# Low parts of a weight piece in one operation, another opening order, and taps moved away from bank changes

## The diff under test

Pieces of product one's weights from the fourth on are loaded by three DMAs instead of one: in the high 64 partitions the two blocks of 128 columns of each 256 are swapped ("turned"). So the low parts that a piece needs, 256 columns of all rows and 128 of the rest, lie side by side and are made in one operation of 384 columns; TensorE reads the swapped blocks in their new place. In the opening the fourth piece is prepared ahead of the first gate, the first gate is made whole on the ordinary path, the first output weights are prepared in period 1, and in the opening's periods a piece's output weights come ahead of bank and tap work instead of behind it. The taps of chunks 4, 8, 12 and of chunks 5, 9, 13 lie in other periods, a first tap of chunk 1 goes to ScalarE, GpSimd's first work waits for the twelfth unit, and ScalarE makes one copy at the very end.

```diff
@@ -65,20 +65,22 @@
     def tap_period(c, grp, k):
         i = grp * NTAP + k
         if c == 1:
-            return [1, 1, 2, 2, 3, 3, 4, 4, 5, 5, 5, 5, 5, 5][i]
+            return [1, 2, 2, 3, 3, 4, 4, 4, 5, 5, 5, 5, 5, 5][i]
         if c % GROUP == 0:
-            return NPAIR * (stage_of(c, 0) - GROUP + i // 4) + (0, 1, 6, 7)[i % 4]
+            return NPAIR * (stage_of(c, 0) - GROUP) + [4, 5, 6, 7, 8, 12, 13, 14, 15, 16, 20, 21, 22, 24][i]
+        if c % GROUP == 1:
+            return NPAIR * (stage_of(c, 0) - 1) + [-2, -1, -1, 0, 0, 3, 3, 3, 4, 4, 4, 5, 5, 5][i]
         return NPAIR * (stage_of(c, 0) - 1) + [-2, -1, -1, 0, 0, 1, 1, 3, 4, 4, 4, 5, 5, 5][i]
 
     def hi_a_period(c):
         if c == 1:
             return 5
-        return NPAIR * stage_of(c, 0) - (17 if c % GROUP == 0 else 6)
+        return NPAIR * stage_of(c, 0) - (17 if c % GROUP == 0 else 4 if c % GROUP == 1 else 6)
 
     def low_a_period(c):
         if c == 1:
             return 6
-        return NPAIR * stage_of(c, 0) - (12 if c % GROUP == 0 else 5)
+        return NPAIR * stage_of(c, 0) - (12 if c % GROUP == 0 else 4 if c % GROUP == 1 else 5)
 
     def hi_b_period(c, half):
         if c == 1:
@@ -92,7 +94,7 @@
 
 
     def by_scalar(c, grp):
-        return c == 1 and grp == 1 or c % GROUP != 0 and c > 1
+        return c % GROUP != 0
 
     SPLIT2 = [8, 9, 14, 15, 24, 25, 28, 30]
 
...
@@ -261,6 +261,13 @@
         s_diag = sem("s_diag")
         s_mix0 = sem("s_mix0")
 
+
+        def turned(q):
+            return q >= 3
+
+        def in_landed(q):
+            return sum(48 if turned(i) else 16 for i in range(q % NSTG, q + 1, NSTG))
+
         def stg_in(q):
             return stg[:, q % NSTG, 0:2 * PW]
 
@@ -337,9 +344,15 @@
                 if q >= NSTG:
                     eng.wait_ge(s_wih, q - NSTG + 1)
                     eng.wait_ge(s_wim, q - NSTG + 1)
-                    eng.wait_ge(s_wir, 2 * (q - NSTG + 1))
-                eng.dma_start(stg_in(q).rearrange("p (g n) -> p g n", g=2),
-                              [w_in_1, w_in_2][l][:, :, j * PW:(j + 1) * PW]).then_inc(s_stgi[q % NSTG], 16)
+                    eng.wait_ge(s_wir, 2 * min(q - NSTG + 1, 3))
+                w, st = [w_in_1, w_in_2][l], stg_in(q).rearrange("p (g n) -> p g n", g=2)
+                if not turned(q):
+                    eng.dma_start(st, w[:, :, j * PW:(j + 1) * PW]).then_inc(s_stgi[q % NSTG], 16)
+                    return
+                eng.dma_start(st[LOW], w[LOW, :, j * PW:(j + 1) * PW]).then_inc(s_stgi[q % NSTG], 16)
+                for t in range(2):
+                    eng.dma_start(st[HIGH, :, (1 - t) * P:(2 - t) * P],
+                                  w[HIGH, :, j * PW + t * P:j * PW + (t + 1) * P]).then_inc(s_stgi[q % NSTG], 16)
 
             def load_out(q):
                 if q >= NSTG:
...
+            eng.wait_ge(s_hid, PLAIN - 4)
             for l in range(2):
                 for half in range(2):
                     differences(l, half)
@@ -405,7 +419,7 @@
         def _(eng):
             def hi_in(q):
                 l, j = divmod(q, NPAIR)
-                eng.wait_ge(s_stgi[q % NSTG], 16 * (q // NSTG + 1))
+                eng.wait_ge(s_stgi[q % NSTG], in_landed(q))
                 eng.activation(wi[l][:, j, 0:2 * PW], stg_in(q), ACT.Copy).then_inc(s_wih, 1)
 
             def hi_out(q):
@@ -509,9 +523,9 @@
             hi_in(2)
             for part in range(4):
                 conv_hi_b(0, part)
+            hi_in(3)
             eng.wait_ge(s_tab, 2)
             eng.activation(tstat[:, 6:7], tstat[:, 7:8], ACT.Silu).then_inc(s_tab, 1)
-            hi_out(0)
 
             def round_gate(u):
                 if u >= NG:
@@ -537,12 +551,8 @@
                         eng.wait_ge(s_glo, last_in_gate(u) + 1)
                     if layer(u // NPAIR) and urank(u) == NG:
                         eng.wait_ge(s_wim, NPIECE)
-                        eng.wait_ge(s_wir, 2 * NPIECE)
                         eng.wait_ge(s_wol, 2 * NPIECE)
-                    if u == 0:
-                        eng.activation(g[:, 0, 0:TOK], hidden_part(0, 0), ACT.Silu).then_inc(s_fn0, 1)
-                        eng.activation(g[:, 0, TOK:2 * TOK], hidden_part(0, 1), ACT.Silu).then_inc(s_fn, 1)
-                    elif layer(u // NPAIR) == 0:
+                    if layer(u // NPAIR) == 0:
                         eng.activation(gate(u), hidden(u), ACT.Silu).then_inc(s_fn, 1)
                     elif u == NUNIT - 1:
                         for t in range(2):
@@ -555,9 +565,12 @@
                     if after_next(u):
                         gate_hi(u - 1)
 
-                for q in range(3, NPAIR):
-                    if (0 if q == 3 else piece_period(q)) == u:
+                for q in range(NSTG, NPAIR):
+                    if piece_period(q) == u:
                         hi_in(q)
+                for q in range(NPAIR):
+                    if out_period(q) == u:
+                        hi_out(q)
                 for s in range(NSTAGE):
                     if layer(s) == 0 and evac_period(s, 1) == u:
                         x2_hi_a(s)
...
-                if 0 < u < NUNIT and layer(u // NPAIR) == 0:
+                if u < NUNIT and layer(u // NPAIR) == 0:
                     round_gate(u)
 
-            from_y(NSTAGE - 1)
+            last = NSTAGE - 1
+            main_free(last)
+            eng.wait_ge(s_x, NPAIR * (last + 1))
+            eng.activation(main[LOW, :], bank_x(last)[HIGH, :], ACT.Copy).then_inc(s_endx, 1)
+            from_y(last)
 
 
         @block.vector
@@ -635,19 +651,24 @@
                                              rest_hi(c, rows)[:, at:at + HT].bitcast(F32),
                                              ALU.mult, ALU.subtract).then_inc(s_xlo, 1)
 
-            def low_in_main(q):
-                l, j = divmod(q, NPAIR)
-                eng.wait_ge(s_stgi[q % NSTG], 16 * (q // NSTG + 1))
+            def low_in_first(q):
+                eng.wait_ge(s_stgi[q], in_landed(q))
                 eng.wait_ge(s_wih, q + 1)
-                eng.tensor_tensor(wi[l][:, j, 2 * PW:3 * PW], stg_in(q)[:, 0:PW],
-                                  wi[l][:, j, 0:PW].bitcast(F32), ALU.subtract).then_inc(s_wim, 1)
+                eng.tensor_tensor(wi[0][:, q, 2 * PW:3 * PW], stg_in(q)[:, 0:PW],
+                                  wi[0][:, q, 0:PW].bitcast(F32), ALU.subtract).then_inc(s_wim, 1)
 
             def low_in_rest(q):
-                l, j = divmod(q, NPAIR)
                 for t, rows in enumerate((LOW, HIGH)):
                     cols = slice(PW + t * P, PW + (t + 1) * P)
-                    eng.tensor_tensor(wi[l][rows, j, 3 * PW:3 * PW + P], stg_in(q)[rows, cols],
-                                      wi[l][rows, j, cols].bitcast(F32), ALU.subtract).then_inc(s_wir, 1)
+                    eng.tensor_tensor(wi[0][rows, q, 3 * PW:3 * PW + P], stg_in(q)[rows, cols],
+                                      wi[0][rows, q, cols].bitcast(F32), ALU.subtract).then_inc(s_wir, 1)
+
+            def low_in(q):
+                l, j = divmod(q, NPAIR)
+                eng.wait_ge(s_stgi[q % NSTG], in_landed(q))
+                eng.wait_ge(s_wih, q + 1)
+                eng.tensor_tensor(wi[l][:, j, 2 * PW:3 * PW + P], stg_in(q)[:, 0:PW + P],
+                                  wi[l][:, j, 0:PW + P].bitcast(F32), ALU.subtract).then_inc(s_wim, 1)
 
             def low_out(q):
                 eng.wait_ge(s_stgo[q % NSTG], 48 * (q // NSTG + 1))
@@ -675,35 +696,23 @@
             eng.wait_ge(s_tapa, NTAP)
             eng.tensor_scalar(x_of(0)[:, 0, COLS[1]], mixa[:, COLS[1]], tstat[:, 4:5], None, ALU.mult)\
                .then_inc(s_chia0, 1)
-            low_in_main(0)
-            low_in_main(1)
+            low_in_first(0)
+            low_in_first(1)
             eng.wait_ge(s_chia0, 1)
             eng.wait_ge(s_last0, 1)
             conv_low_a(0)
             conv_low_b(0)
             low_in_rest(0)
-            low_in_main(2)
-            for q in range(1, 3):
-                low_in_rest(q)
-            low_out(0)
-
-
...
@@ -758,7 +767,8 @@
                 eng.wait_ge(s_tail, s)
                 eng.wait_ge(s_x, NPAIR * (s + 1))
                 eng.tensor_copy(tail[HIGH, :], bank_x(s)[LOW, :]).then_inc(s_fromx[1], 1)
-                eng.tensor_copy(main[LOW, :], bank_x(s)[HIGH, :]).then_inc(s_fromx[1], 1)
+                if s < NSTAGE - 1:
+                    eng.tensor_copy(main[LOW, :], bank_x(s)[HIGH, :]).then_inc(s_fromx[1], 1)
 
             def sum_tail(s):
                 tail_free(s)
@@ -780,7 +790,10 @@
             def sum_main(s):
                 eng.wait_ge(s_mm2, NPAIR * (s + 1))
                 eng.wait_ge(s_fromy, s + 1)
-                eng.wait_ge(s_fromx[emptier(s)], from_x_before(s) + 2)
+                if s < NSTAGE - 1:
+                    eng.wait_ge(s_fromx[emptier(s)], from_x_before(s) + 2)
+                else:
```

(45 more changed lines are left out.)

## The program it belongs to

```python
def reference(x, weight, moe_w_in, moe_w_out, moe2_w_in, moe2_w_out):
    w = np.exp(weight - weight.max(-1, keepdims=True))
    w = w / (w.sum(-1, keepdims=True) + 1e-9)
    # out[b, s, h] = sum over k of w[h, k] * x_padded[b, s + k, h]
    x = np.einsum('hk,bskhg->bshg', w, x_unf).reshape(B * S, 192)
    h = x @ moe_w_in
    x = (h / (1 + np.exp(-h))) @ moe_w_out
    h = x @ moe2_w_in
    g = np.where(h > 0, h, np.exp(np.minimum(h, 0)) - 1)
    return g @ moe2_w_out
```

## The kernel as it stood

| | |
|---|---|
| median of three runs | 1031.45 us (1031.4 to 1032.1) |
| the profiled execution | 1031.88 us, its span 1030.1 us |
| PE busy | 1016.5 us (99%), 9256 matmuls |
| DVE (VectorE) busy | 804.1 us (78%) |
| ACT (ScalarE) busy | 803.7 us (78%) |
| POOL (GpSimd) busy | 188.2 us (18%) |
| chain that ended last | PE 87%, DVE 7%, issue 3%, ACT 1% |
| granted TensorE clock | full in all 40 slices of the page |
| DMA | 21.47 MB; 180, 91 and 69 GB/s in the first three of the page's 40 slices, 1 to 32 from the fourth on |
| one tap on VectorE (L610, 512 columns) | 0.67 us in steady state |
| one issue of a load on SyncE in the opening | 0.43 to 0.69 us |

### One profiled run, no edit

The page is one execution under the profiler, slowest core; times in us unless marked ns, Lnnn a source line. Parts: engine busy times, 40 slices in busy tenths (PEclk is TensorE's granted clock), DMA queues, the critical chain, the costliest instruction groups (busy, mean ns, idle before and its releaser), DMA issues.

```text
span 1030.1 us, 22427 instructions
## 1 busy us (share of the span) xinstructions
PE 1016.5 (99%) x9256; PEld 953.0 (93%) x9256; DVE 804.1 (78%) x962; ACT 803.7 (78%) x930; POOL 188.2 (18%) x139
## 2 busy tenths in 40 slices
PE   8999999999999999999999999999999999999998
PEld 7999999888999999888899999888889999988887
DVE  7979787777988867767897875787788887576766
ACT  7887878878867767878877777888796776788785
POOL 0100014333200001333310000243330000033330
PEclk9999999999999999999999999999999999999999
DMA  6321000001000000000100000000011000000000
GB/s 180 91 69 31 14 2 1 17 17 32 17 16 17 17 1 1 7 12 17 32 17 17 17 17 1 1 17 7 11 32 32 2 1 2 2 1 16 17 7 26
DMA packets 19957, 21.47 MB, mean 21 GB/s; under 512 B 4496, under 2 KB 14736, under 8 KB 19856
## 3 DMA queue, kind: packets, MB, share of 16 engines
q1 hardware_dynamic: 19552, 19.64, 7.1%
q10 hardware_dynamic: 304, 0.40, 0.1%
HBM read 13.74 MB, written 6.29 MB: 19 GB/s over the span
## 4 chain that ended last, share of the span: by engine, by line
PE 87%; DVE 7%; issue 3%; ACT 1%; SPq 1%; DMA 1%; DVEq 0%; ACTq 0%
PE ring L947 44%; PE hid L914 43%; DVE glo L710 2%; DVE mixa L610 1%; DVE tail L768 1%; DVE tail L760 1%; DVE main L761 0%; DVE stg L723 0%; DVE tail L771 0%; DMA stg<-w_in 0%; DVE g L723 0%; ACT g L553 0%; ACT g L551 0%; DVE wi L649 0%; DMA tap<-tap_rows 0%
## 5 line engine op out<-in xcount | busy, mean ns | idle before, releaser
L914 PE MATMUL hid<-xs,wi 64*128 64x512 f32 x4335 | 864.7, 377 | 2.7 <-DVE wi L642 0.9
L947 PE MATMUL ring<-ghi,wo 64*128 64x512 f32 x3054 | 763.3, 377 | 5.5 <-DVE tail L771 2.4
L914 PEld LDWEIGHTS hid<-xs,wi 64*128 64x128 f32 x4335 | 695.6, 186 | 33.1 <-DVE g L723 3.3
L947 PEld LDWEIGHTS ring<-ghi,wo 64*128 64x128 f32 x3054 | 486.3, 186 | 27.2 <-issue 8.5
L947 PE MATMUL ring<-glo,wo 64*128 64x512 f32 (+1 forms) x1092 | 396.6, 376 | 0.0
L710 DVE TENSOR_TENSOR glo<-g,ghi 128x1024 fp32r<-128x1024 f32 x214 | 261.3, 1221 | 66.6 <-ACT ghi L520 66.6
L394 POOL TENSOR_TENSOR gsum<-glo 128x512 fp32r<-128x512 f32 x124 | 179.4, 1447 | 695.5 <-DVE glo L710 695.5
L947 PEld LDWEIGHTS ring<-glo,wo 64*128 64x128 f32 (+1 forms) x1092 | 203.0, 186 | 5.9
L546 ACT ACTIVATE g<-hid 128x1024 f32<-128x1024 f32 x126 | 128.6, 1020 | 69.2 <-PE hid L914 67.0
L947 PE MATMUL ring<-gsum,wo 64*128 64x512 f32 x472 | 177.5, 376 | 0.0
L520 ACT ACTIVATE ghi<-g 128x1024 fp32r<-128x1024 f32 x127 | 133.5, 1051 | 47.8 <-PE ring L947 47.2
(11 more groups left out here) (78 smaller groups left out, 554.7 us busy)
## 6 DMA issues: line engine op xcount, KB each, us to landing
stg<-w_in SPq DMA_DIRECT2D x16, 256.0 KB, 3.2
outT<-main SPq DMA_DIRECT2D x16, 256.0 KB, 2.0
xa<-x_rows SPq DMA_DIRECT2D x15, 259.0 KB, 3.1
outT<-tail SPq DMA_DIRECT2D x16, 128.0 KB, 2.3
xb<-x_rows SPq DMA_DIRECT2D x30, 65.5 KB, 2.9
stg<-w_out SPq DMA_DIRECT2D x16, 96.0 KB, 2.3
stg<-w_out SPq DMA_DIRECT2D x16, 64.0 KB, 2.2
stg<-w_out SPq DMA_DIRECT2D x16, 32.0 KB, 2.1
```

Source lines behind the costliest of these rows:

```text
L914: return eng.matmul(hidden_part(u, t), wt, in_turn(mv), start=start, stop=stop)
L947: return eng.matmul(to, wo[layer(s)][rows, j, k:k + P], in_turn(tile[rows, v % NG, t * TOK:(t + 1) * TOK]), start=rows != LOW and j == 0 a ...
```

## Expected

TensorE bounds the steady state, VectorE the opening; taps -3.3 us, opening -1 and end -0.5 sum to -4.8 us, shaded to -4.0: 1027.4 us, 8 times in 10 between 1024.2 and 1031.2.

## Measured

The kernel now needs 0.63% less time.

The changed kernel takes 1025.41 us (median of four runs, 1024.23 to 1025.69) against 1031.45: a ratio of 0.9937 with a 95% interval of 0.9924 to 0.9949, 6.0 us faster. The profiled execution took 1025.65 us, its span is 1023.9 us.

A forecast was written before the change was run, and what follows sets the result against it.

The forecast's parts named there:

- What bounds the kernel: Steady state: TensorE sets the time, 96 matmuls per undisturbed 10 us; VectorE, 90% to 98% busy, empties banks late.
- Hand-backs from layer two to layer one: Where layer two returns to layer one: each costs about 1 us; moved taps take back 0.3 us at each of three.
- Changes of banks inside layer two: Second layer: each change costs 0.4 us; moving taps takes back 0.2 us at each of twelve.
- The opening: Start of kernel, VectorE the limit: -2.9 us of its work against +1.9 us for a later fifth piece, net -1 us.
- One operation of 384 columns: A piece's low parts on VectorE: about 0.63 us instead of 0.42 + 0.60, 0.4 saved for each of four pieces.
- The end: Last chain of the kernel: ScalarE takes a copy of 0.70 us from VectorE, -0.5 us.
- The shading by 0.8 us for a backlog that returns: Whole sum cut from -4.8 to -4.0 us, since VectorE's backlog returns at the next period with some of the gain.
- The way to a slower kernel: Late fifth piece holds ScalarE, first output weights and TensorE 4 us, moved taps return only 1 us: 1034.0 us.

## Afterwards

### Why the time came out at 1025.4 us, and which steps of the forecast held

The main cause is where the taps stand. With the new tables of periods alone, everything else as before, the kernel took 1024.43 us instead of 1031.46: all of the gain and 1 us more, since the new opening cost 1 us. Before, VectorE did two taps, 1.53 us together, in the period ahead of the one in which it empties the banks of product two at a hand-back. It reached its sum of the tail 2.2 us after ScalarE had made its part ready, TensorE had no bank to write to, and lost 9 or 10 matmuls of 0.104 us. After, VectorE came 0.6 us behind ScalarE and TensorE lost none: 0.9 to 1.2 us at each of three hand-backs, 3.25 us. Inside layer two one tap stood at that place, and moving it gave 1.3 us for each of three groups of four stages, 3.9 us.

**The forecast: 1027.4 us, 1024.2 to 1031.2; measured 1025.41.** The direction and the range held, the range in part by luck: the terms for the taps and the shading fell short by 4.7 us together, and an opening that was forecast 2 us too good took back nearly half of that. The 0.5 us forecast for the end did not show in the span either.

- **What bounds the kernel: right.** It said that TensorE sets the time and that VectorE, late with the emptying, makes the gaps at changes of banks. It gave VectorE's load there as 90% to 98%; the two windows have 90% and 94%, the 98% is the opening's. With the tables in place the windows that had 92 and 86 matmuls hold 96.
- **Hand-backs from layer two to layer one, forecast -0.9 us, measured -3.25 us: the term for the taps that was mis-sized most.** The forecast read the cost of one rightly, 10 matmuls or about 1 us, and then took back 0.3 of it without saying why no more. The two taps, 1.53 us, were more than the whole gap, so it closed fully, three times. With only these taps put back the hand-backs gained 0.00 us each and the kernel took 1027.54 us. ScalarE's rounding, which the change moved too, stood in its new period in that kernel, so moving it gains nothing by itself; whether the taps alone would have brought the whole gain was not run.
- **Changes of banks inside layer two, forecast twelve times 0.2 = -2.4 us, measured -3.9 us: right that the taps in VectorE's queue make the gap, again too small, and not right in what TensorE waits for.** In the main it was not an emptied bank but a bank of product one, which VectorE's second step of the ELU frees; that step stood behind the tap and the emptying. The closed gaps of a group are 0.57, 0.56, 0.30 and 0.29 us, nearer to the whole 0.4 us that the forecast read than to the half that it took, and 0.41 us came back (below). They gave 1.30 to 1.32 us for each group of four stages whose periods hold taps, and 0.00 in the fourth group, which has none. That group is a control within the same trace. A kernel with the old periods for chunks 5, 9 and 13 alone, so with the hand-backs as before, kept these 1.3 us for each group.
- **The opening, forecast -1 us, measured +1.0 us: wrong in sign.** The forecast had both sides, less work on VectorE (-2.9 us) and a later fifth piece (+1.9 us), and netted them as if VectorE's saved time were all on the path. It was not: VectorE was then busy 17.00 of the 20 us from 20 us on instead of 19.52, it waited too. The piece itself was only 1.0 us late (ScalarE took it at 18.82 us instead of 17.83), but it held ScalarE's queue, with the first output weights behind it, and TensorE waited 2.4 us. Unit 4 stood 3.8 us late; most of it was made up by unit 12. Unnamed in the forecast was the clock: TensorE's granted clock was 1.00 up to 20 us, 0.52 in the next 2 us, behind the wait, 0.50 from 22 to 26 us, and 1.00 again from 28 us. Of its two levels, 2.4 and 1.2 GHz, that is the lower; at it 2 us held 12 matmuls instead of 22. With the opening's pieces loaded by one DMA each ScalarE took the piece at 17.3 us instead of 18.8, the clock stayed up in the execution with a trace, and the kernel took 1023.93 us, 1.5 us less, though VectorE's low parts took longer again. With the three DMAs kept and only the first output weights put back ahead of the first gate it took 1023.40 us. The three DMAs in the old order of the opening cost nothing (1031.78 against 1031.45 us), and the new order without them nothing (1023.93 against 1024.43 with the tables alone). So, as far as these times can be told apart, it is the two together, a late piece with the first output weights behind it, that cost the opening its time; the intervals of these kernels overlap.
- **One operation of 384 columns, forecast 0.63 us, measured 0.56 us** against 0.42 + 0.60 in three: right. But with this and its loads alone the kernel took 1031.78 us, a ratio of 1.0001 [0.9992, 1.0011]: what it saves on VectorE and what the later piece costs come out even.
- **The end, forecast -0.5 us: not seen in the span.** From VectorE's first copy out of the last banks to its last sum it was 2.85 us before and 2.37 after, as forecast. But from the last unit's function to the end of the span it was 12.61 and 12.58 us: the last stores took 0.44 us more (2.64 and 3.08 us from the last sum to the end). Over the other runs' traces this stretch varies from 12.15 to 13.02 us, so 0.5 us can be neither shown nor denied.
- **The shading by 0.8 us for a backlog that returns: wrong.** Through the stages of layer one behind each hand-back the difference of the units' starts stays constant to 0.02 us. Inside a group some does return (0.41 us at the end of the first stage of each, where four periods in a row now hold a tap: TensorE has a new short gap there, for the ELU's second step), and it is in the 1.3 us.
- **The way to a slower kernel**, to 1034.0 us by a late fifth piece holding TensorE 4 us while the taps return 1 us (and, for that sum, the end its 0.5): its first half came true almost as told, 3.8 us at unit 4. It did not decide, since all but 1.0 us of it was made up within eight units, and the taps returned 7.2 us.

On the clock the Trainium skill, "TensorE: Matmul & The Clock Gate", Part 1, says that the array has two effective clocks, 1.2 GHz and 2.4 GHz, and goes to the lower one after being idle. This case's traces agree on both: 0.50 and 1.00 are the values of whole windows, and the fall follows a wait. They also show that a wait does not always bring it: with the opening's pieces loaded by one DMA each, 4 matmuls from 18 to 20 us left the clock at 1.00.

On the loads, the Trainium skill, "DMA: Bandwidth & Descriptors", section "Anatomy of one DMA — SWDGE (gpsimd) path", gives a DMA about 2 us that do not depend on its size (for GpSimd's path; these are SyncE's). This case's profiles agree in kind: a load of 256 KB took 3.2 us (the median) from issue to landing before, one of 128 KB 2.7 and of 64 KB 2.5 us after. For the fifth piece itself it was 4.04 us before and 2.66 us for its last part after. Here the issues came on top, one after another on SyncE: the first load of the fifth piece was issued at 14.90 us instead of 13.77, since the fourth piece had taken two more issues, and its own last one at 16.14.

What stays open: how much of the opening's +1.0 us is the lower clock and how much the wait that led to it. Executions of one kernel differ by 0.45 to 1.9 us (3.4 with the output weights put first), each kernel has a trace of one execution, and no two runs differ in the clock alone.

### What to carry to other kernels

Where a bottleneck engine has short gaps at a recurring hand-over, find the engine whose operation ends each gap, and look at what its queue does in the one period before: here moving two taps of 1.53 us past it returned a whole gap of 0.9 to 1.2 us each time. Price such a move by the gap, counted in missing matmuls, and not by half or a third of it; and look for a new gap where the work is put, which took back 0.4 us of 1.7 in each group here. A shorter operation that is paid for with more DMA issues gained nothing here where an engine was waiting for that load (ratio 1.0001), and together with other work queued behind the same load it lost 1 us or more; leave the first, awaited pieces in one DMA each, or let nothing that TensorE needs stand behind them.

### What the runs showed of the hardware that was not expected

A single wait of 2.4 us early in the kernel was followed by about 7 us at the lower granted clock, worked out from the clock column (0.52, 0.50, 0.50 and 0.77 in four windows of 2 us). The windows of TensorE after (16 to 28 us):

```profile
16.00:18.00 2.00, 2.00 (x17) 1.77 (x14) 1.23 (x1) 1.62 (x2) 0.00 (x0) 1.00 0.65 169
18.00:20.00 2.00, 0.38 (x4) 0.00 (x0) 0.45 (x1) 1.18 (x4) 0.00 (x0) 1.00 0.47 141
20.00:22.00 2.00, 1.25 (x6) 1.15 (x8) 1.10 (x4) 2.00 (x3) 0.00 (x0) 0.52 0.47 138
22.00:24.00 2.00, 2.00 (x12) 1.67 (x12) 1.95 (x4) 2.00 (x5) 0.00 (x0) 0.50 0.60 131
24.00:26.00 2.00, 2.00 (x12) 1.68 (x10) 1.97 (x4) 1.81 (x4) 0.00 (x0) 0.50 0.72 219
26.00:28.00 2.00, 2.00 (x18) 1.79 (x16) 1.96 (x6) 0.47 (x1) 0.00 (x0) 0.77 0.33 89
```

The "busy" column stays at 2.00 while 12 matmuls are done instead of 22: only the count and the clock column tell. How long the lower clock lasts differs. In the kernel with only the taps of chunks 5, 9 and 13 put back, whose opening is the same and whose wait was 1.9 us, it had gone by 24 us:

```profile
20.00:22.00 2.00, 1.59 (x8) 1.44 (x10) 1.10 (x3) 2.00 (x4) 0.00 (x0) 0.56 0.45 133
22.00:24.00 2.00, 2.00 (x14) 1.74 (x12) 1.91 (x5) 2.00 (x5) 0.00 (x0) 0.58 0.42 101
24.00:26.00 2.00, 2.00 (x22) 1.87 (x22) 2.00 (x3) 1.71 (x5) 0.00 (x0) 1.00 0.67 182
```

Whether it explains the spread between executions is not shown. With the output weights first the two executions at a mean clock of 1.0 took 1022.85 and 1023.03 us, the one at 0.997 took 1023.77 and the one at 0.996 took 1026.24. But with the opening's pieces loaded by one DMA each, two executions at a mean clock of 1.0 took 1023.13 and 1024.41 us, and the two at 0.998 lay between them.
